# Recurrence of batches 1 to 3 issued in pieces inside the feed-forward of the batch ahead, and the two large weights loaded and split beside batch 0's recurrence

### What does this kernel compute?

```python
# 1. recurrence, for each batch and head
for t in range(S):
    cur = einsum('bhd,bhe->bhde', u * k[t], v[t])
    y[t] = einsum('bhd,bhde->bhe', r[t], state + cur)
    state = w[t][..., None] * state + einsum('bhd,bhe->bhde', k[t], v[t])
x = y.transpose(0, 2, 1, 3).reshape(B, S, H * D)
# 2. four causal attention experts, two of four chosen for each position by x @ w_gate
for e in range(E):
    a = softmax(causal(scale * (x @ wq[e]) @ (x @ wk[e]).T))
    out += weight_of_e(position) * (a @ (x @ wv[e]) @ wo[e])
# 3. layer norm and feed-forward
xn = (out - mean) / sqrt(var + 1e-6) * g_ln
return out + maximum(xn @ w_ch1, 0.0) @ w_ch2
```

### Which lines change?

Only batch 0's four units run ahead now. Unit i of batch b+1 is issued in pieces inside the feed-forward of batch b: that feed-forward is 72 ticks (a tick is one block of nine 256-column matmuls or of six 384-column ones), unit i begins at tick 12 + 13 i, and each engine issues its piece behind the feed-forward's own work of the tick. Every unit has single buffers, and those of batches 1 to 3 share one pair of PSUM banks; the units of batch 0 no longer overlap, each runs from its loads to its outputs before the next begins. r, k, w are loaded with positions on the partitions (192 contiguous bytes each) straight into the padded tiles, the diagonal term stays in SBUF, and w is transposed and copied to SBUF before the scans. The check of the decays' range reads all of w in one more load, 8 exponentials of 128x2304 on ScalarE. The two large weights are loaded whole, and split on ScalarE, VectorE and GpSimd, during batch 0's units.

```diff
--- before.py
+++ after.py
-        def turns(eng, turn):
-            turn(0, 0, 0)
-            with eng.Fori(0, B - 1) as b:
-                for i in range(1, HP + 1):
-                    turn(b * HP + i, b, i)
-            for i in range(1, HP):
-                turn((B - 1) * HP + i, B - 1, i)
+        def wide_bank(un, piece):
+            if un >= HP:
+                return mx_ps[:, :, :].rearrange("p a n -> p (a n)")[:, 0:S]
+            bank = {"w": sc_ps[:, 0, :, :], "k": sc_ps[:, 1, :, :], "r": tp2[:, :, :], "back": mx_ps[:, :, :]}[piece]
+            return bank.rearrange("p a n -> p (a n)")[:, 0:S]
+        FIRST, PERIOD = 12, 13
+        OF_M = 2 * FT
...
@@ sync
+            load_first(0)
+            for j, home in enumerate((check_a, check_b)):
+                sp.dma_start(home[:, :], all_w[:, j * (WL // 2):(j + 1) * (WL // 2)]).then_inc(check_in[j], 16)
+            load_expert(0)
+            load_expert(2)
+            for un in range(HP):
+                if un + 1 < HP:
+                    load_rows(un + 1)
+                store_y(un)
+                if un + 1 < HP:
+                    load_heads(v, un + 1, vc, v_in)
+                if un == 1:
                     load_expert(1)
+                if un == 0:
+                    sp.dma_start(w2_raw[:, :, :], w_ch2.rearrange("(t p) n -> p t n", p=P)).then_inc(w2_in, 16)
+                if un == 1:
+                    sp.dma_start(w1_raw[:, :, :], w_ch1.rearrange("(t p) n -> p t n", p=P)).then_inc(w1_in, 16)
...
+                sp.wait_ge(y_stored, 16 * HP * (b + 2))
+                sp.dma_start(xs[:, :, :], x_rows[bass.ds(general + (b + 1) * S, S), :].rearrange(
+                    "(c p) d -> p c d", p=P)).then_inc(x_in, 16)
...
@@ vector
+            def unit(b, t):
+                for i in range(HP):
+                    un, at_tick = (b + 1) * HP + i, t - FIRST - PERIOD * i
+                    if at_tick == 0:
+                        keys(un)
+                    if at_tick == 1:
+                        growth(un, FRONT)
+                    if at_tick == 2:
+                        growth(un, REAR)
+                    if at_tick == 3:
+                        queries(un)
+                    if at_tick == 5:
+                        masked(un, 0)
+                    if at_tick == 7:
+                        masked(un, 1)
+                        sums(un)
+                    if at_tick == 9:
+                        carried(un)
+                    if at_tick == 11 and i + 1 < HP:
+                        decays(un + 1, FRONT)
+                    if at_tick == 12:
+                        if i + 1 < HP:
+                            decays(un + 1, REAR)
+                        y_half(un, 0)
+                        y_half(un, 1)
...
@@ tensor
+            for un in range(HP):
+                key_rows(un)
+                query_rows(un)
+                keys_back(un)
+                pairs(un, 0)
+                pairs(un, 1)
+                key_values(un)
+                if un + 1 < HP:
+                    decay_rows(un + 1)
+                outputs(un, 0)
+                outputs(un, 1)
+            def unit(b, t):
+                for i in range(HP):
+                    un, at_tick = (b + 1) * HP + i, t - FIRST - PERIOD * i
+                    if at_tick == 0:
+                        key_rows(un)
+                    if at_tick == 2:
+                        query_rows(un)
+                    if at_tick == 4:
+                        keys_back(un)
+                    if at_tick == 5:
+                        pairs(un, 0)
+                    if at_tick == 7:
+                        pairs(un, 1)
+                    if at_tick == 8:
+                        key_values(un)
+                    if at_tick == 10 and i + 1 < HP:
+                        decay_rows(un + 1)
+                    if at_tick == 11:
+                        outputs(un, 0)
+                    if at_tick == 12:
+                        outputs(un, 1)
...
                         ffn_in(b, m, f)
+                        if more:
+                            unit(b, m * OF_M + f)
+                    for j in range(FT):
+                        f = j % (FT // 2) * 2
+                        ffn_out(b, 2 * m + j // (FT // 2), range(f, f + 2))
+                        if more:
+                            unit(b, m * OF_M + FT + j)
+                        if more and m == NPAIR - 1:
+                            pe.wait_ge(h_lo, (b + 1) * (NPAIR * FT))
+                            if j == FT - 4:
+                                x_turned(b + 1, range(2))
+                            if j == FT - 2:
+                                x_turned(b + 1, range(2, KT))
```

More of the change, by code:

```diff
@@ L74, in build @@
         gain = sb("gain", [P, KT])
+        edges = sb("edges", [P, 2])
+        sums_w = sb("sums_w", [P, 2 * CHECKS])
+        inside = sb("inside", [P, 2 * CHECKS])
+        row_ok = sb("row_ok", [P, 1])
+        rows_ok = sb("rows_ok", [1, 2], mybir.dt.int32)
         wqk_hi = sb("wqk_hi", [P, KT, 2 * E * HD], F32R)
@@ L290, in build @@
         FG = FT // KT
[L291 to L302, removed]
+        assert FG * KT == FT and FG * DM == F
         def expert_piece(n):
@@ L825, in _, with check @@
-            for j in range(PREP):
-                padded(0, j, 0)
-            padded(0, 0, 1)
-            keys_out(0)
-            padded(0, 1, 1)
-            padded(0, 2, 1)
-            act.wait_ge(small_in, 32)
-            def turn(un, b, i):
+            def check(j):
+                act.wait_ge(check_in[j // 2], 16)
+                wide = WL // CHECKS
+                rows = (check_a, check_b)[j // 2][:, j % 2 * wide:(j % 2 + 1) * wide]
+                for side, scale in ((0, STEEP), (1, -STEEP)):
+                    act.wait_ge(check_ok, 2 * j + side)
+                    nc.scalar.activation(scrap[:, :], rows, ACT.Exp, bias=edges[:, side:side + 1], scale=scale,
+                                         accum_out=sums_w[:, 2 * j + side:2 * j + side + 1]).then_inc(check_ok, 1)
@@ new lines, in high_w2 @@
+            def high_w2(j):
+                ts = slice(j * FG, (j + 1) * FG)
+                act.wait_ge(w2_in, 16)
+                nc.scalar.activation(w2_hi[:, ts, :], w2_raw[:, ts, :], ACT.Copy).then_inc(w2_hi_ok, 1)
+            act.wait_ge(const_ok, 1)
+            decays_out(0)
+            for un in range(HP):
+                back_out(un)
+                early(un, 0)
+                early(un, 1)
+                states(un)
+                if un + 1 < HP:
+                    decays_out(un + 1)
+                if un < HP - 1:
+                    check(un)
+                    high_expert(un)
+                if un == HP - 2:
+                    check(HP - 1)
+                    act.wait_ge(check_ok, 2 * CHECKS)
+                    for j in range(FT // FG):
+                        high_w2(j)
+                if un == HP - 1:
+                    for t in range(KT):
+                        high_w1(t)
@@ new lines, in unit @@
+            def unit(b, t):
+                for i in range(HP):
+                    un, at_tick = (b + 1) * HP + i, t - FIRST - PERIOD * i
+                    if at_tick == -1 and i == 0:
+                        decays_out(un)
+                    if at_tick == 4:
+                        back_out(un)
+                    if at_tick == 6:
+                        early(un, 0)
+                    if at_tick == 8:
+                        early(un, 1)
+                    if at_tick == 9:
+                        states(un)
+                    if at_tick == 10 and i + 1 < HP:
+                        decays_out(un + 1)
@@ L981, in by_chunk, with backwards, fresh @@
                 return x.rearrange("p (c t) -> p c t", c=NC)
-            def decays(un, i, between=lambda c: None):
-                par = i % HP
-                dve.wait_ge(w_full, un + 1)
-                dve.wait_ge(sq_ok, un * 2)
-                dve.wait_ge(khat_ok, un)
-                for c in range(NC):
+            def backwards(x, first, last):
+                return x[:, last:first - 1:-1] if first else x[:, last::-1]
+            def fresh(b):
+                if b:
+                    dve.wait_ge(y2_full, b * NPAIR)
+                    dve.wait_ge(yt_full, b * NPAIR)
+                dve.memset(at[HALF:P, :, :, 0:HALF], 0.0)
+                dve.memset(carry[:, :, :], 0.0)
+                dve.memset(by_chunk(suf[:, :])[:, :, C - 1:C], 1.0)
+                for pad, fill in ((pad_w, 1.0), (pad_k, 0.0), (pad_r, 0.0)):
+                    last = dve.memset(pad[:, :, :, D:HALF], fill)
+                last.then_inc(fresh_ok, 1)
@@ L1050, in y_half, with carried @@
-            def y_half(un, i, g):
+            def carried(un):
+                dve.wait_ge(kv_full, un + 1)
+                dve.wait_ge(y_full, un * G)
+                for c in range(NC - 1):
+                    if c:
```

(108 more changed lines are left out.)

769 lines of the change are left out of this document (310 added, 459 removed).

### What does the profiler show before the change?

The page is one execution under the profiler, slowest core; times in us unless marked ns, Lnnn a source line. Parts: engine busy times, 40 slices in busy tenths (PEclk is TensorE's granted clock), DMA queues, the critical chain, the costliest instruction groups (busy, mean ns, idle before and its releaser), DMA issues.

```text
span 795.4 us, 17722 instructions
## 1 busy us (share of the span) xinstructions
PE 733.4 (92%) x6922; PEld 678.7 (85%) x6922; DVE 441.6 (56%) x1056; ACT 368.0 (46%) x838; POOL 149.1 (19%) x159
## 2 busy tenths in 40 slices
PE   4887888887799999999899999989999999999998
PEld 4766766676788799999779999987899998879998
DVE  5888888886567643136675212667622246764221
ACT  4667767775356532125664112457512235662210
POOL 4567566764101100000011000001100000110000
PEclk9999999999899999999999999999999999999999
DMA  6665857675100010000001000000100000000000
GB/s 168 173 149 115 228 120 184 149 144 112 53 1 1 17 45 21 21 11 11 1 2 60 21 16 7 21 1 1 62 11 11 21 21 1 2 2 1 21 21 21
DMA packets 102193, 40.63 MB, mean 51 GB/s; under 512 B 86000, under 2 KB 101488, under 8 KB 102128
## 3 DMA queue, kind: packets, MB, share of 16 engines
q1 hardware_dynamic: 101856, 38.55, 19.0%
q0 software_dynamic: 272, 1.18, 0.5%
HBM read 30.19 MB, written 9.54 MB: 50 GB/s over the span
## 4 chain that ended last, share of the span: by engine, by line
PE 69%; DVE 11%; ACT 9%; issue 7%; POOL 1%; ACTq 0%; DVEq 0%; DMA 0%; SPq 0%; POOLq 0%
PE sc_ps L1459 20%; PE tp L1581 19%; PE sc_ps L1596 5%; PE tp L1488 4%; PE mx_ps L1502 3%; PE tp L1459 3%; PE mx_ps L1459 3%; DVE grow L1009 3%; DVE suf L991 2%; PE sc_ps L1471 2%; PE mx_ps L1596 2%; ACT pr L878 1%; DVE carry L1046 1%; ACT scrap L772 1%; PE sc_ps L1473 1%
## 5 line engine op out<-in xcount | busy, mean ns | idle before, releaser
L966 ACT ACTIVATE hT_hi<-sc_ps 128x256 fp32r<-128x256 f32 x144 | 54.8, 384 | 192.5 <-PE sc_ps L1459 192.5
L1459 PE MATMUL sc_ps<-aT_hi,w_hi 128*128 128x256 f32 x432 | 123.1, 285 | 0.0
L1459 PE MATMUL sc_ps<-aT_hi,w_lo 128*128 128x256 f32 x432 | 122.2, 283 | 0.0
L1459 PE MATMUL sc_ps<-aT_lo,w_hi 128*128 128x256 f32 x432 | 122.2, 283 | 0.0
L1301 DVE SCALAR_TENSOR_TENSOR hT_lo<-sc_ps,hT_hi 128x256 fp32r<-128x256 f32 x144 | 60.7, 424 | 72.0 <-ACT hT_hi L966 71.4
L1581 PE MATMUL tp<-w_hi,hT_hi 128*128 128x384 f32 x288 | 97.2, 338 | 0.0
L1581 PE MATMUL tp<-w_hi,hT_lo 128*128 128x384 f32 x288 | 96.8, 336 | 0.0
L1581 PE MATMUL tp<-w_lo,hT_hi 128*128 128x384 f32 x288 | 96.7, 336 | 0.0
L757 POOL TENSOR_TENSOR spread<-coef,gate 128x256 f32<-128x256 f32 x24 | 14.2, 612 | 367.0 <-issue 325.6
L1459 PEld LDWEIGHTS sc_ps<-aT_lo,w_hi 128*128 128x128 f32 x432 | 82.3, 190 | 0.0
L1459 PEld LDWEIGHTS sc_ps<-aT_hi,w_lo 128*128 128x128 f32 x432 | 82.3, 190 | 0.0
(11 more groups left out here) (185 smaller groups left out, 1707.9 us busy)
## 6 DMA issues: line engine op xcount, KB each, us to landing
nat_w<-in_w SPq DMA_DIRECT2D x16, 288.0 KB, 3.3
nat_k<-in_k SPq DMA_DIRECT2D x16, 288.0 KB, 3.8
nat_r<-in_r SPq DMA_DIRECT2D x16, 288.0 KB, 4.1
vc<-in_v SPq DMA_DIRECT2D x32, 144.0 KB, 2.9
stage<-in_moe_w_ch SPq DMA_DIRECT2D x6, 768.0 KB, 5.7
x_scratch<-ystage SPq DMA_DIRECT2D x16, 288.0 KB, 4.2
out<-ost SPq DMA_DIRECT2D x24, 192.0 KB, 1.9
xs<-x_scratch SPq DMA_DIRECT2D x3, 1152.0 KB, 5.6
```

The source lines that it names most:

```text
L966: nc.scalar.activation(hT_hi[:, n % FT, :], sc_ps[:, n % 4 // 2, n % 2, 0:TF], ACT.Relu).then_inc(h_hi, 1)
L1459: last = pe.matmul(o, a, c, start=(i == 0), stop=(i == len(ops) - 1), skip_group_check=True)
```

### What were the times without the change?

| what | value |
| --- | --- |
| median of 3 runs | 799.12 us (798.75 to 799.48) |
| profiled execution, its own time | 796.91 us |
| its span | 795.4 us |
| TensorE matmul busy | 733.4 us, 92% |
| VectorE busy | 441.6 us, 56% |
| ScalarE busy | 368.0 us, 46% |
| GpSimd busy | 149.1 us, 19% |
| chain that ended last, by engine | TensorE 69%, VectorE 11%, ScalarE 9%, issue 7% |
| DMA | 102193 packets, 40.63 MB |
| store of one unit's result to the scratch tensor | 4.2 us to landing, x16 |

### What was expected?

It took TensorE, issuing feed-forward matmuls back to back, to bound the kernel behind the recurrence. 799 - 106 (front) + 104 (moved work) + 56 (stops) + 9 (reloads) = 862 us, 8 times in 10 between 822 and 900.

### Did it help?

Slower: a run takes 15.8% more time than it did.

The changed kernel takes 924.65 us (921.65 to 930.42, 4 runs) against 798.93 us: ratio 1.1582, 95% interval 1.1518 to 1.1647, slower by about 126 us. The span of the profiled execution grew from 795.4 to 919.7 us, by 124.3.

What follows compares the result with a forecast made beforehand.

Steps and rivals of the forecast that it cites:

- the overlap gains at most 12 - 8.7 us for a moved unit: Feed-forward: a moved unit costs 8.7 us of TensorE work there against about 12 in the old front; slower 0.88, faster 0.09.
- the serial front uses that up: Front: batch 0's four units lose their overlap, which consumes whatever the moved units gain.
- TensorE's own work for the moved units is 104 us: Feed-forward: twelve units at about 8.7 us each of transposes, key-value products, pairs and outputs add 104 us.
- The prediction's rows: TensorE work per unit: four transpose sets at 0.80, key-value products 0.72, two pair sets about 1.3, two output sets 1.33.
- The front gives back 106 us: Front: batch 0's transposes begin near 100 us instead of 207.57, saving about 106 us if the larger loads keep up.
- a head of 12, 72 for the units, 11 to store and reload: Front: time before the units, time for batch 0's four units, then storing the result and loading it back uncovered.
- A serial unit was put at 19 us: Front: one batch 0 unit without overlap, followed down its chain of operations, takes 19 us instead of 12.
- Stops of 4.7 us in each unit and 3 us for each reload, 65 us in all: Feed-forward: late handoffs stop TensorE, 56 us over the units; reloads beginning eight ticks before the end add 9 us.
- the sum: Whole kernel: 799 - 106 + 104 + 56 + 9 = 862 us, from front saving, TensorE work, stops and reload waits.

### Why the change made it slower, and why the prediction was too low

The kernel became 126 us slower because the twelve units of batches 1 to 3 cost more inside the feed-forward than they had cost in the pipeline that ran ahead of it, while the four that stayed lost that pipeline. With all pieces left out the changed kernel took 706.39 us, so twelve units cost 218 us, 18 each; the old pipeline did all 16 in 207.6 us, under 13 each. The 18 us are 9.1 of TensorE's own (with its pieces alone, waiting for nothing, the kernel took 815.92 us) and 9.1 of handoffs, 6.0 of them idle time and the rest mostly matmuls at half clock. The feed-forward had no idle TensorE time to fill: before, its matmuls stood back to back.

Point by point, against the prediction of 862 us (that is, 63 us slower; it was 126, outside the range of 822 to 900):

- *Slower, because the overlap gains at most 12 - 8.7 us for a moved unit and the serial front uses that up.* Right. The direction and its reason hold: where TensorE waited for nothing in the feed-forwards, the kernel took 815.92 us, still 17 more than before. A kernel with all units serial ahead of everything took 953.53 us at 20.5 us a unit, against the old pipeline's 799 us: single buffers alone cost that much, and interleaving won back only 29 us of it.
- *TensorE's own work for the moved units is 104 us.* It took 34.9 us in each of three feed-forwards, 105 us, and that the two agree is luck. The prediction's rows add up to 9.2 us a unit, 110 us, and not to the 8.7 that it used. Measured were 95 us for the pieces at full clock (31.7 us a batch with nothing to wait for) and 10 more for pieces at half clock, which the prediction did not have.
- *The front gives back 106 us.* It gave back 93. The prediction's terms (a head of 12, 72 for the units, 11 to store and reload) add up to 95 us and not to the 100 that it used; the front took 114.5. A serial unit was put at 19 us. The first took 27.3 from its key transposes to the next unit's, with 5.5 us of waiting for VectorE's keys and 4.2 for the next decays in it, the next two 21.6 and 20.7, and 20.5 apart they stood where all 16 ran serially. The stretch from the last output to batch 0's transposes was put at 11 us and took 19. 8 us of that was VectorE standing still for 11.16 us in a comparison of eight numbers while GpSimd split a weight; with that split moved the transposes began at 106.7 us instead of 114.5.
- *Stops of 4.7 us in each unit and 3 us for each reload, 65 us in all.* Nearly right as a total: idle TensorE time was 71.5 us. The places were right in part: 25.9 us for the queries, 11.4 for the carries, 5.6 before the key-value products, 12.2 for the reload, and no wait at the last outputs. Not on the list was the first load of the decays in each batch (14.4 us together), issued only when its tiles had been cleared at tick 9. Nor was what made the queries the longest wait, scans that GpSimd stretched from 0.46 to as much as 1.64 us.
- *What the sum left out.* This is the step that failed: it charged a stop with its idle time and nothing else, so that the feed-forward's own matmuls were taken to cost what they had cost before. They took 88.7 us instead of 76.7 in each batch, 36 us together. With TensorE's pieces alone they took 82.0 us at full clock: 5.3 us a batch are the changes between kinds of matmul, 16 us in all. Most of the remaining 20 us is the lower of the two clock levels, 1.2 instead of 2.4 GHz, behind idle stretches: the granted clock was 0.92 to 0.93 in these feed-forwards and 1.00 before, and starts behind a 4.8 us wait were 0.32 us apart instead of 0.17. In each batch 38 of these matmuls fall into stretches of half clock and take 10.5 us; at the mean spacing of the kernel that waits for nothing, 0.152 us, they would take 5.8, so I estimate 14 us in all for the clock. The other 6 or so are the matmuls just ahead of a wait, which are counted with their whole duration.

The sum missed the span's growth of 124.3 us by 61. The front makes 13 of that, idle time 6.5, the feed-forward's own matmuls 36, the next batch's transposes behind the reload 3.6 and the pieces 0.7, together 60. The 36 us alone would have brought the prediction to 898 us, just inside its range; the front's 13 took it out.

Much of the loss could be mended, but not all of it was. With GpSimd's two operations moved, the first loads earlier and the pieces one tick earlier the kernel took 841.47 us, with the reload relaxed 836.55 us at a clock of 0.99 to 1.00 in the feed-forwards. Against the old kernel TensorE's 37 us a batch for the moved units, 111 us, then nearly cancel with the 107 us that the front gives back (100.2 us for 207.6). The rest of its span's 39 us is idle time in the feed-forwards (20), matmuls there that take longer than with nothing to wait for (9) and later starts behind each batch's transposes (7). So even with every handoff ready the interleaving wins next to nothing: by estimate, the 815.92 us of the kernel whose pieces wait for nothing, less the 14 us by which the mended front is shorter, is 802 us. Not tried: batch 0's units with the old double buffers, beside pieces for the rest.

### What carries over to other kernels?

Work moved under an engine that is already full is not hidden; it costs its own time, each handoff's idle time, the lower clock behind it, and a late start at each change between kinds of matmul. Compare that sum with what the work cost in the pipeline it leaves, not with what it costs alone. When an operand moves from PSUM to SBUF, look at what GpSimd runs beside its readers, before anything is rescheduled.

### What I had not expected of the hardware

- A VectorE comparison of 128x8 elements took 11.16 us beside three GpSimd subtractions of 10.21 us together, and 0.99 us beside one of 1.80 us, ending each time with GpSimd. In the long case it had begun before the first of the three (91.37 for 92.29 us) and stood through all of them.
- Filling a 4.8 us wait of TensorE with 76 small matmuls restored full clock behind it (starts 0.17 us apart instead of 0.32) and gained nothing: at the next handoff TensorE came earlier, what it waited for came later, the wait was 2.87 us instead of 0.96, and the clock was down behind that one (924.49 to 941.75 us over four runs, for 924.65).
- Changing between kinds of matmul costs time on both sides of the change: the feed-forward's own matmuls took 82.0 instead of 76.7 us in each batch at full clock, with 36 groups of pieces between them, about 0.15 us for each.
- Moving the large loads to another queue did not help the small ones right beside them: the wait for the second unit's decays stayed at 7.0 us (7.1 before the move). The waits of the third and fourth unit fell, from 2.5 and 4.7 us to 0.7 and none.
